# Attention, GELU feed-forward and routed experts on one core: the second batch's attention inside the feed-forward, scores as 64x64 tiles, dense queries

### Which function is being tuned?

```python
# 1. attention: batch 2, 8 heads, 768 positions, head size 64
k_sum = k.reshape(B, H, 24, 32, 64).max(axis=3)       # one key per block of 32
v_sum = v.reshape(B, H, 24, 32, 64).mean(axis=3)
scores_l = where(|i - j| < 16, q @ k.T / 8, -1e9)     # window
scores_s = q @ k_sum.T / 8 + log(32)
a = softmax(concat([scores_l, scores_s]))
x = (a @ concat([v, v_sum])).reshape(1536, 512)
# 2. feed-forward: w_in (512, 2048), w_out (2048, 512)
h = x @ w_in
x = (h * sigmoid(1.702 * h)) @ w_out
# 3. eight experts; each row goes to the one of the largest gate logit
logits = x @ w_gate
e = argmax(logits)
out = softmax(logits)[e] * (relu(x @ w1[e]) @ w2[e])  # w1 (8, 512, 1024), w2 (8, 1024, 512)
```

### What was edited?

Groups 0 to 11 (`FAST`) keep a stage of their own. The feed-forward's steps are written out, and the steps of its first two chunks take up the groups 12 to 23: scores and context at even steps, turned weights and queries at odd ones, beside the hidden matmuls. The contexts of groups 8 to 11 move there too, and so do the second batch's keys and values. A tile of queries is loaded as 128 dense rows and turned once for two groups; the scores are eight 64x64 matmuls, one for each head, into two banks. Keys and values have three buffers each. The feed-forward's weights are streamed, four steps ahead, once for each chunk.

```diff
+    AHEAD = 4
+    FAST = GB
+    DEEP = 2 * TPC
-    q_src = q.rearrange("b (p e) (t s) d -> b t e s p d", e=2, s=QG)
+    q_src = q.rearrange("b h (t s) d -> b t s h d", s=P)
...
-        qst = sba("qst", [P, RING, PAIRS, P])
+        qst = sba("qst", [P, RING, DM])
-        qbd = sba("qbd", [P, 2, PAIRS * P])
+        qT = sba("qT", [P, 2, PAIRS, P])
...
+        def context_group(n):
+            g = tick(n) - 4            # tick(n) = FAST + n // 2
+            return g if n % 2 == 0 and n < 2 * NF and DEEP <= g < G else None
+        def score_group(n):
+            g = tick(n) - 2
+            return g if n % 2 == 0 and n < 2 * NF and FAST <= g < G else None
+        def turn_group(n):
+            g = tick(n) - 3
+            return g if n % 2 == 1 and n < 2 * NF and DEEP < g < G else None
+        def query_group(n):
+            g = tick(n) - 1
+            return g if n % 2 == 1 and n < 2 * NF and FAST <= g < G else None
+        def head_at(a, e):
+            return 2 * e + a // 2, QG * (a % 2 ^ e)
+        LATE_KEYS = {0: 3, 1: 4, 2: 5}
...
-            def load_weights(f):
-                sp.dma_start(wi[:, :, f * P:(f + 1) * P], wi_src[:, :, f * P:(f + 1) * P]).then_inc(w_landed[f], 16)
-                sp.dma_start(wo[:, f, :], wo_src[:, f, :]).then_inc(w_landed[f], 16)
+            def load_weights(n):
+                f = n % NF
+                if n >= AHEAD:
+                    sp.wait_ge(wil_ok, n - AHEAD + 1)
+                sp.dma_start(wi[:, n % AHEAD, :, :], wi_src[:, :, f * P:(f + 1) * P]).then_inc(w_landed[n % AHEAD], 16)
+                if n >= AHEAD:
+                    sp.wait_ge(wol_ok, n - AHEAD + 1)
+                sp.dma_start(wo[:, n % AHEAD, :], wo_src[:, f, :]).then_inc(w_landed[n % AHEAD], 16)
...
-            dve.memset(qst[:, :, :, :], 0.0)
...
             def step(n):                      # vector engine
+                    if score_group(n - 1) is not None:
+                        total(score_group(n - 1))
+                        guarded(score_group(n - 1))
+                        inverse(score_group(n - 1))
                     ... gf, g_lo ...
+                if score_group(n) is not None:
+                    score(score_group(n), 6, CH // 2)
+                if context_group(n) is not None:
+                    context_low(context_group(n), 7)
+                if score_group(n) is not None:
+                    maximum(score_group(n))
...
+            def query(p, bank):               # tensor engine
+                m = p % RING
+                pe.wait_ge(q_in[m], 16 * (p // RING + 1))
+                after(pe, qt_ok, p)
+                transposes(bank, lambda a: qst[:, m, a * P:(a + 1) * P], PAIRS).then_inc(tq_ps, 1)
+            def scores(g, bank, at):
+                u, p, t = g % 2, g // 2, g % 2 * QG
+                pe.wait_ge(qt_ok, p + 1)
+                pe.wait_ge(kc_ok, 2 * (g + 1))
+                after(pe, s_sb, g)
+                for c in range(2):
+                    for e in range(2):
+                        for a in (2 * c, 2 * c + 1):
+                            _, r = head_at(a, e)
+                            last = pe.matmul(ps[r:r + QG, bank + e, at + c * KEYS:at + (c + 1) * KEYS],
+                                             qT[D * e:D * e + D, p % 2, a, t:t + QG], kcat[D * e:D * e + D, u, a, :],
+                                             start=True, stop=True)
+                last.then_inc(s_ps, 1)
...
+            for i in range(FAST):
+                scores(i, 1, 0)
+                if i >= 3:
+                    after(pe, pt_ok, i - 4)
+                    turn_weights(i - 3, 3 + (i - 3) % 2)
+                if i >= 4:
+                    after(pe, xlo_ok, i - 5)
+                    context(i - 4, 5 + (i - 4) % 2)
+                if i % 2 == 0 and i + 2 < FAST:
+                    query(i // 2 + 1, 0)
+                if i < ST // 2:
+                    values(i)
...
-            def step(n, u, c, f):
+            def step(n):
+                c, f = divmod(n, NF)
+                if n < STEPS:
+                    hidden(n)
+                beside(n)                     # context, scores, turned weights, queries, late keys
...
+                if n >= 1:
+                    project(n - 1, 1 - n % 2, f == 1, f == 0)
...
+                behind(n)                     # late keys and values, gate logits of the first chunk
...
-            steps(pe, step)
+            for n in range(STEPS + 1):
+                step(n)
```

More of the change, by code:

```diff
@@ L129, in attention_gelu_ffn_routed_experts @@
         rs = sba("rs", [P, 2, PAIRS])
+        gap = sba("gap", [P, RAW_AT - ATTN_WORDS])
+        wi = sba("wi", [P, AHEAD, KD, P])
+        wo = sba("wo", [P, AHEAD, DM])
         attn.close()
[L131 to L145, removed]
         early.close()
@@ L218, in bcast, with turned_keys @@
             return ap.unsqueeze(axis).broadcast_to(shape)
[L220 to L226, removed]
+        KEY_BANKS = (3, 5, 1)
         assert ST == 6 and B == 2
-        def turned_keys(n, r, e):
+        def turned_keys(n, r, e, bank, pairs):
@@ L232, in turned_keys @@
             at = PAD + n * STRETCH
[L233 to L243, removed]
@@ L245, in attention_gelu_ffn_routed_experts @@
-        LAST_BANKS = (6, 0, 1, 4)
[L247 to L260, removed]
+            count = len(pairs)
@@ L262, in attention_gelu_ffn_routed_experts, with late_bank @@
+        def head_at(a, e):
+            return 2 * e + a // 2, QG * (a % 2 ^ e)
+        LATE_KEYS = {0: 3, 1: 4, 2: 5}
+        SUMS_SLOT = 5
+        def late_bank(at):
+            return 4 if at == ST // 2 else 6
+        TURN_SLOTS = {NF + 1 + i: i for i in range(TPC)}
+        LOGIT_SLOT = NF + 6
         block = ctx.enter_context(nc.Block())
@@ L265, in _, with load_q @@
         def _(sp):
[L266 to L271, removed]
+            def load_q(p):
+                if p >= RING:
+                    sp.wait_ge(tq_ps, p - RING + 1)
+                sp.dma_start(qst[:, p % RING, :].rearrange("p (h d) -> p h d", d=D), q_src[p // ST, p % ST]
+                             ).then_inc(q_in[p % RING], 16)
             def load_window(g):
@@ L301, in _ @@
             load_q(0)
             load_keys(2)
-            load_values(0)
             load_q(1)
-            load_values(1)
-            load_keys(3)
-            load_keys(4)
+            for n in range(ST // 2):
+                load_values(n)
             load_q(2)
-            load_values(2)
-            load_keys(5)
+            sp.wait_ge(pads, 1)
+            for g in range(RING):
+                load_window(g)
             load_q(3)
[L312 to L328, removed]
+            for i in range(FAST):
+                if i % 2 == 0:
+                    load_q(i // 2 + RING)
+                if RING <= i:
+                    load_window(i)
+                if i in (2, 4, 6):
+                    load_keys(ST // 2 + i // 2 - 1)
+                if i in (3, 5, 7, 9):
+                    load_weights((i - 3) // 2)
+                if i == 8:
+                    sp.dma_start(wg[:, :, :], w_gate.rearrange("(k p) e -> p k e", p=P)).then_inc(wg_landed, 16)
@@ L331, in load_raw1 @@
+            for n in range(ST // 2, ST):
+                load_values(n)
             def load_raw1(e, half):
@@ L340, in load_raw2, with store_rows @@
                                  ).then_inc(raw2_in[half], 16)
-            for c in range(NC_):
-                if c == NC_ - 1:
+            def store_rows(c):
+                sp.wait_ge(x2a_ok, 2 * (c + 1))
+                sp.wait_ge(x2v_ok, 2 * (c + 1))
+                for a in range(TPC):
+                    t = TPC * c + a
+                    sp.dma_start(x2_dram[t * P:(t + 1) * P, :], x2[:, a, :]).then_inc(x2_st, 16)
+            for n in range(STEPS):
+                if n + AHEAD < STEPS:
+                    load_weights(n + AHEAD)
+                if context_group(n) is not None and context_group(n) + RING < G:
+                    load_window(context_group(n) + RING)
+                if query_pair(n) is not None and query_pair(n) + RING < G // 2:
+                    load_q(query_pair(n) + RING)
+                if n in (NF + 1, 2 * NF + 1):
+                    store_rows(n // NF - 1)
+                if n == STEPS - NF + 8:
                     sp.wait_ge(first_known, 1)
@@ L351, in _ @@
                         load_raw2(e, half)
[L352 to L356, removed]
+            store_rows(NC_ - 1)
             sp.wait_ge(meta_ok, 1)
@@ new lines, in keys_of, with subtract_max, normalise @@
+                pool.tensor_copy(kcat[:, u, :, LOC:KEYS], ksum[:, g // GB, :, :]).then_inc(kc_ok, 1)
+            def subtract_max(g):
+                u = g % 2
+                pool.wait_ge(mx_ok, g + 1)
+                by = by_act(g)
+                pool.tensor_tensor(sc[:, u, by:, :], sc[:, u, by:, :], bcast(mx[:, u, by:], 2, [P, PAIRS - by, KEYS]),
```

(276 more changed lines are left out.)

390 lines of the change are left out of this document (166 added, 224 removed).

### What did one profiled run look like?

The page is one execution under the profiler, slowest core; times in us unless marked ns, Lnnn a source line. Parts: engine busy times, 40 slices in busy tenths (PEclk is TensorE's granted clock), DMA queues, the critical chain, the costliest instruction groups (busy, mean ns, idle before and its releaser), DMA issues.

```text
span 603.2 us, 10187 instructions
## 1 busy us (share of the span) xinstructions
PE 563.7 (93%) x3106; PEld 460.0 (76%) x3107; DVE 318.7 (53%) x516; ACT 272.1 (45%) x504; POOL 143.1 (24%) x206
## 2 busy tenths in 40 slices
PE   4999998999999999999999999689899999999893
PEld 3567886788888888888888887567788888888672
DVE  6676776544545344555435756773828222158621
ACT  3478887444445434444434456334435122246420
POOL 3377882000000000000000011401715212136611
PEclk9999999999999999999999999888899999999898
DMA  7976778300001000000100520108814511127100
GB/s 195 237 154 143 179 182 287 123 1 0 0 0 70 0 1 1 0 0 13 58 2 1 218 78 0 71 17 314 313 54 179 175 35 52 35 67 261 60 18 24
DMA packets 62703, 54.55 MB, mean 90 GB/s; under 512 B 33679, under 2 KB 49039, under 8 KB 62672
## 3 DMA queue, kind: packets, MB, share of 16 engines
q1 hardware_dynamic: 60112, 46.56, 25.2%
q0 software_dynamic: 2560, 7.61, 3.6%
HBM read 47.86 MB, written 7.08 MB: 91 GB/s over the span
## 4 chain that ended last, share of the span: by engine, by line
PE 86%; DVE 4%; DMA 3%; ACT 2%; issue 2%; SPq 1%; POOL 0%; DVEq 0%; ACTq 0%; POOLq 0%
PE ps L1096 69%; PE ps L1090 7%; PE ps L1142 3%; DMA qst<-in_q_dram 2%; PE ps L1117 2%; PE ps L1205 2%; PE ps L1163 2%; DMA kst<-in_k_dram 1%; PE ps L1154 1%; DVE onehot L875 1%; DVE w1s L1041 1%; SPq L270 1%; ACT w1s L717 1%; DVE hT_lo L939 1%; PE ps L1338 0%
## 5 line engine op out<-in xcount | busy, mean ns | idle before, releaser
L1096 PE MATMUL ps<-w1s,xs_hi 128*128 (+1 forms) x240 | 78.8, 411 | 3.4 <-DVE xs_lo L934 3.4
L485 POOL COPY gix<-gather_ix 128x1 int32 (+1 forms) x17 | 11.2, 661 | 286.9 <-DVE gather_ix L921 260.2
L1096 PE MATMUL ps<-xhi,wi_hi 128*128 128x512 f32 x192 | 76.2, 397 | 1.3 <-DVE wi_lo L789 1.3
L1096 PE MATMUL ps<-wo_hi,g_hi 128*128 128x512 f32 x192 | 75.7, 394 | 0.4 <-DVE g_lo L845 0.4
L1096 PE MATMUL ps<-xhi,wi_lo 128*128 128x512 f32 x192 | 74.9, 390 | 0.0
L1096 PE MATMUL ps<-wo_hi,g_lo 128*128 128x512 f32 x192 | 74.8, 390 | 0.0
L1096 PE MATMUL ps<-xlo,wi_hi 128*128 128x512 f32 x192 | 74.8, 389 | 0.0
L1096 PE MATMUL ps<-wo_lo,g_hi 128*128 128x512 f32 x192 | 74.7, 389 | 0.0
L843 DVE TENSOR_TENSOR gf<-ps,sig 128x512 f32<-128x512 f32 x48 | 33.2, 691 | 60.6 <-ACT sig L636 60.6
L636 ACT ACTIVATE sig<-ps 128x512 f32<-128x512 f32 x48 | 28.7, 599 | 74.7 <-PE ps L1096 74.6
L1096 PEld LDWEIGHTS ps<-w1s,xs_hi 128*128 128x128 f32 x240 | 46.1, 197 | 12.9 <-issue 3.8
(11 more groups left out here) (193 smaller groups left out, 1055.7 us busy)
## 6 DMA issues: line engine op xcount, KB each, us to landing
over_xhi<-in_moe_w_dram SPq DMA_DIRECT2D x10, 1024.0 KB, 4.9
over_xlo<-in_moe_w_dram SPq DMA_DIRECT2D x20, 512.0 KB, 4.7
vwin<-in_v_dram SPq DMA_DIRECT2D x20, 192.0 KB, 3.4
kst<-in_k_dram SPq DMA_DIRECT2D x6, 512.0 KB, 5.1
qst<-in_q_dram SPq DMA_DIRECT2D x48, 64.0 KB, 3.1
vst<-in_v_dram SPq DMA_DIRECT2D x6, 512.0 KB, 4.7
x_rows<-x SPq DMA_DIRECT2D x12, 256.0 KB, 2.5
wi<-in_moe_w_in_dram SPq DMA_DIRECT2D x1, 2560.0 KB, 10.6
```

The costliest lines, as they stand in the source:

```text
L1096: last = pe.matmul(dst, lhs[x], rhs[y], start=start and i == 0, stop=stop and i == 2)
```

### How long did it take before?

| | before |
|---|---|
| median time, us | 603.77 |
| profiled execution: time / span, us | 604.89 / 603.2 |
| mean granted TensorE clock | 0.979 |
| busy: PE / PEld / DVE / ACT / POOL, us | 563.7 / 460.0 / 318.7 / 272.1 / 143.1 |
| chain that ended last: PE / DVE / DMA / ACT | 86% / 4% / 3% / 2% |

### What happened to the run time?

New time over old: 1.0147, so slower.

The kernel became slower: 611.56 us (median of 4 runs, 609.81 to 615.57) against 603.52; the ratio is 1.0147, with a 95% interval of 1.0092 to 1.0202. The profiled execution took 609.81 us with a span of 608.1 us, against 604.89 and 603.2 before, so the traces show 4.9 us of the loss of 8.0; the two longest runs had a lower mean granted clock (0.958 and 0.961, against 0.974 in the profiled one).

The account below looks back on a forecast made before the run. TensorE was taken to bound the feed-forward, without a gap, and nearly to set attention's pace. From 603.8 us, 56 came off ahead of the feed-forward and about 39 came back inside it: about 587 us, range 573 to 601.

Parts of the forecast that it names:

- DVE and ACT have room enough for the rest: Feed-forward with moved groups: DVE (busy 47.21 of 100 us) and ACT (43.53) can take the moved work that is not TensorE's.
- 5 us for all waits of TensorE on the softmax: Feed-forward with moved groups: TensorE meets the softmax in order and waits about 5 us, part of the 39 us back.
- 56 us off the path: Ahead of the feed-forward: twelve groups, second batch's keys and values and the drain leave; it begins near 50, not 106.
- put 39 back: Inside the feed-forward: 25 us for twelve groups, 3.8 leftovers, about 6 late keys and values, about 5 waits.
- Twelve groups were to take about 2.9 us each: First attention stage: first score near 14.5 us, then twelve groups at about 2.9 us, against 3.67 a group before.
- The 4.55 us that were read as a wait for queries: Attention before the change: one query-load wait of 4.55 us, among what makes a group take 3.67 us, not 2.53.
- What moves is paid in full: Feed-forward: TensorE has no room (100.00 of 100 us busy), so moved work costs its full time; about 2.05 us a group.
- The strongest way to the other side: Sixteen small score matmuls run serially, 1.8 us a group: 13 us in feed-forward, about 7 in first stage; slower overall 0.14.
- the 0.7 of the forecast: Scores of a moved group: 0.7 us, since four 64x64 tiles can only partly overlap, against 0.89 before.

### Why was the prediction wrong?

The forecast was 587 us, the measurement 611.6. The step that failed is "DVE and ACT have room enough for the rest", with 5 us for all waits of TensorE on the softmax. The main cause of the loss is the exchange of function tables on ACT: with a group's exponent in every second step of the feed-forward, ACT loads the exponent's table and then the sigmoid's again, 1.28 us each, 24 loads in all, in its queue ahead of the copy that TensorE waits for. With the sigmoid replaced by a tanh, which needs no load, and all else equal (both kernels with transposes that nobody reads where TensorE waits in the attention stage, which keep its clock up), the time fell from 610.6 to 601.0 us. Those 9.6 us are more than the 8.0 us by which the change was slower. In the changed kernel without these transposes the tanh brought 4.5 us, to 607.0, at a mean granted clock of 0.949 to 0.971. Without the loads and with the transposes the change is worth 0.7% (ratio 0.9931), because nearly all that it moves is paid again.

The loads are not the whole misfit: 601.0 is still 14 us above the forecast. The forecast took 56 us off the path and put 39 back. Counted from the same point, 106.45 us, 52.1 us came off and 57.0 were paid: 29.6 for attention's matmuls, 9.9 for waits, 5.1 at the lower clock, 5.5 for matmuls that had run ahead of that point, about 5 for the feed-forward's own matmuls behind small ones, and about 2 not traced. Step by step:

- The feed-forward was to begin near 50 us instead of 106, 56 us off the path: it began at 54.4. Counted from the first matmul of the feed-forward, which in the kernel before started at 97.7 and not at 106.45, where its unbroken run began, the gain is 43.4 us. The base was taken too late: 24 hidden matmuls, 5.5 us, had run ahead of 106.45, during the drain, and the new kernel has to do them in its feed-forward. That is nearly a third of the 18.0 us by which the cost was put too low.
- Twelve groups were to take about 2.9 us each from a first score near 14.5: they took 38.7 us from 15.7, 3.2 a group. Near enough. With all 24 groups in a stage of their own and the new tiles the group took 3.29 us, as before (3.30), though its chain on TensorE had shrunk from 2.53 us to 0.57 + 0.58 + 0.62 + half of 0.60 = 2.07. So TensorE did not set that pace; the busy shares point to the softmax (ACT 8.82 of 10 us, TensorE 6.55). The 4.55 us that were read as a wait for queries are a transfer's time; TensorE stood still for 0.8 us of it.
- "What moves is paid in full", about 35 us of TensorE's time (25 for twelve groups, 3.8 for leftovers, 6 for late keys and values): right in kind. The matmuls of attention took 29.6 us inside the feed-forward. Not in the sum were the feed-forward's own matmuls, which took about 5 us more where they follow small ones.
- Waits of TensorE on the softmax were put at about 5 us, and "DVE and ACT have room enough for the rest": this is the step that failed. TensorE waited 9.9 us inside the feed-forward, 6.4 of it for ACT's copy of the turned weights, and lost another 5.1 us at the lower clock, a term that the sum did not have. ACT's 43.5 us of work in 100 were read as room, but the two functions that now meet on it need different tables; the busy share of a stage that holds only one of them cannot show that. The code showed it: an exponent and a sigmoid in one step. With tanh all five waits on the copy vanished.
- The strongest way to the other side was that score matmuls run one after the other, 1.8 us a group, which ends near 607 us: they took 0.57 us, less than the 0.7 of the forecast. The rival was the wrong one; that its time lies near the measured one is chance.
- Not foreseen: the first stage leaves TensorE idle (28.3 of 40 us busy, where it was 39.0), and the clock falls more often. In the profiled run of the changed kernel the first eight matmuls of the feed-forward, right behind a wait of 3.1 us, took 0.43 us from start to start instead of 0.23. Transposes without use in those waits kept the clock full up to 80 us; they gained 1.0 us in the changed kernel, which is within the noise, and 6.0 us in the one with tanh. Idle time is not the only thing that goes before a fall: from 220 to 230 us the changed kernel's TensorE was busy 10.00 of 10 us, and the granted clock was 0.83.

The interleaving as made, undone alone, gave 604.3 us: it cost 7.3 us. The rest of the change (tiles, dense queries, streamed weights) made, taken together, no measurable difference, with a ratio of 1.0017 (0.9989 to 1.0044). What stays open is the wait of 3.4 us for the late keys, of which GpSimd's additions of value rows, which slow DVE's work beside them, explain 1.1 (without them it was 2.3); why the clock was lower in the kernel without those additions, which took 6.0 us more than the change; why the clock falls where TensorE is busy; and why the transposes gain so much less beside the table loads. An order of ACT's queue that puts the copy ahead of the exponent, which might hide the loads without a tanh, was not tried.

### What carries over to other kernels?

Before work is moved beside other work, list the functions that each engine will then alternate between, and price each switch from a row (1.28 us here, twice a group); a busy share does not show it. Where the receiving stage has no gap on the bounding engine, the moved work on that engine is paid in full (29.6 us here, against 43.4 won), so the move is worth only the waits that it removes. Count both sides of such a sum from the same point, the first instruction of the stage and not where it becomes steady.

### What did the runs show of the hardware?

- A change of function table cost 1.28 us and nothing more that the trace shows: in the changed kernel the exponent ended at 180.77 us, the load began at 180.80, and the sigmoid started at 182.09. The Trainium skill (ScalarE: Activation LUTs, What ACT_TABLE_LOAD costs) states about 1283 ns, with which the trace agrees, and a drain of about 1380 ns on top, which no switch here shows. The Trainium skill (ScalarE: Activation LUTs, Table sets) puts tanh in the same set as the exponent; the kernel with tanh had no load between the two, which agrees.
- The scores of a group on 64x64 tiles, sixteen instructions, took 0.57 us, 0.036 each, where the eight on the whole array took 0.89, 0.11 each. In the group at 40.4 us they start in four bursts of four, and the four of a burst start within 0.02 us of each other: tiles in different quarters of the array work side by side.
- In this case a thinner stage went with a lower clock in the next one. In the profiled run of the changed kernel TensorE was busy 28.3 of 40 us in the attention stage (14 to 54 us); the granted clock was 0.96 there and 0.93 from 54 to 80 us. In that of the kernel with tanh alone it was busy 31.0, and the clock was 0.87 and 0.74, so it differs from execution to execution. With transposes without use, 37.3 of 40 us busy, both were 1.00 in both kernels. Within one kernel the time follows the clock: with tanh and the transposes 596.0 us at a mean of 0.982 and 604.4 at 0.967.
